# Attention output transposed, made of products with 32 stationary columns, with the diagonal inside the masked scores

## The edit

The output y is made transposed. What was the moving operand (v, or the state) is now the stationary one, in groups of 32 columns, and the masked scores (or r) stream through it, 128 columns at a time. The 384 columns of y are 12 groups, and group n goes to strip n % 4 of 32 PSUM partitions. A head has 48 columns, so the middle group of a pair of heads holds 16 of each; for it GpSimd copies v with zeros into `v_mid`. A tile has 12 products with the state and 16 with the scores. The diagonal of the scores now holds the diagonal term: GpSimd (ScalarE in the opening) writes it, and VectorE copies the scores above the diagonal over it. ScalarE takes y out of PSUM. The transposes, `y_tok`'s addition and GpSimd's product with v are gone. The update of the state is a slot of its own, and the loads of the first weights are issued by SyncE.

```diff
+G32 = 32
+GROUPS = DM // G32
+PAIR_GROUPS = PD // G32
+TAIL = D - G32
+VZ0 = KT * NT * P - PAIRS * 2 * G32
...
+INTRA = [[], []]
+for half in range(2):
+    mine = [PAIR_GROUPS * q + g for q in range(PAIRS) for g in ((0, 1), (1, 2))[half]]
+    for turn in range(2):
+        for strip in range(4):
+            INTRA[half].append([n for n in mine if n % 4 == strip][turn])
...
+        v_mid = x2T_flat[:, VZ0:]
+
+        def group_of(q, g):
+
+            n = PAIR_GROUPS * q + g
+            return n // 4, n % 4
...
-            return 5, 6, 5, 7
+                return (0, 1, 2, 4) if j % 2 else (5, 6, 7, 3)
+            return 5, 6, 7, 5
...
+            def v_middle(i, j):
+
+                if not (early(i) and j == 0):
+                    pool.wait_ge(yT_done, i)
+                pool.sem_inc(v_mid_begun, 1)
+                nc.gpsimd.tensor_copy(v_mid.rearrange("p (q b x) -> p q b x", q=PAIRS, x=TAIL)[:, :, 0:4:3],
+                                      rkv_of(i, j)[:, 2].rearrange("p (q b x) -> p q b x", q=PAIRS, x=TAIL)[:, :, 2:4]
+                                      ).then_inc(v_mid_ready, 1)
+
...
+            def diagonal(i, j):
+
                 pool.wait_ge(ruk_summed, i + 1)
-                nc.gpsimd.tensor_tensor(mine[:, 0].rearrange("p (h d) -> p h d", d=D),
-                                        mine[:, 2].rearrange("p (h d) -> p h d", d=D),
-                                        ruk[:].unsqueeze(2).to_broadcast([P, H, D]), ALU.mult).then_inc(dv_ready, 1)
-
+                pool.wait_ge(yT_done, i)
+                pool.sem_inc(diag_begun, 1)
+                for half in range(2):
+                    bonus = ruk[:, half * PAIRS:(half + 1) * PAIRS].unsqueeze(2).to_broadcast([P, PAIRS, C])
+                    nc.gpsimd.affine_select(out=attn[:, half], in_=bonus, compare_op=ALU.is_equal, fill=0.0, base=0,
+                                            pattern=[[0, PAIRS], [1, C]], channel_multiplier=-1).then_inc(diag_done, 1)
+
+            def tile(a, j, following=True):
+                i = a * J + j
+                diagonal(i, j)
+                v_middle(i, j)
+                if following:
+                    scale(i + 1, (j + 1) % J)
+                decayed_keys(i, j)
+                if following:
+                    products(i + 1, (j + 1) % J)
+
...
+            def diagonal(j):
+
+                act.wait_ge(ruk_summed, j + 1)
+                if j == 0:
+                    act.wait_ge(pool_ready, POOL_SETUP)
+                if j >= 2:
+                    act.wait_ge(yT_done, j - 1)
+                for half in range(2):
+                    for q in range(PAIRS):
+                        one = half * PAIRS + q
+                        last = nc.scalar.activation(attn_of(j, j)[half][:, q], ident[:], ACT.Copy,
+                                                    scale=ruk[:, one:one + 1])
+                    last.then_inc(diag_done, 1)
+
+            def yT_copy(a, j):
+
+                i = a * J + j
+                y_bank = banks_of(i, j)[2]
+                act.wait_ge(yT_done, i + 1)
+                if not early(i):
+                    act.wait_ge(xT_lo_done, a * KT)
+                nc.scalar.activation(yT[:, :, j * C:(j + 1) * C],
+                                     ps[:, y_bank, 0:DM].rearrange("p (k n) -> p k n", k=KT), ACT.Copy).then_inc(
+                                         yT_copied, 1)
             def xT_split(a):
+                act.wait_ge(yT_copied, (a + 1) * J)
                 for k in range(KT):
-                    act.wait_ge(xT_done, KT * a + k + 1)
-                    nc.scalar.activation(xT_hi[:, k], ps[:, XT_BANKS[k]], ACT.Copy).then_inc(xT_hi_done, 1)
+                    nc.scalar.activation(xT_hi[:, k], yT[:, k], ACT.Copy).then_inc(xT_hi_done, 1)
...
+            above = causal[:].bitcast(mybir.dt.int32)
+
             def mask(i, j):
                 dve.wait_ge(scores_done, i + 1)
-                if early(i):
-                    if j >= 2:
-                        dve.wait_ge(att_done, j - 1)
-                else:
-                    dve.wait_ge(att_done, i)
                 for half in range(2):
-                    nc.vector.tensor_tensor(attn_of(i, j)[half],
-                                            ps[:, banks_of(i, j)[half]].rearrange("p (q n) -> p q n", n=C),
-                                            causal[:].unsqueeze(1).to_broadcast([P, PAIRS, C]), ALU.mult).then_inc(
-                                                masked, 1)
+                    dve.wait_ge(diag_done, 2 * i + half + 1)
+                    dve.sem_inc(masks_begun, 1)
+                    nc.vector.copy_predicated(attn_of(i, j)[half], above.unsqueeze(1).to_broadcast([P, PAIRS, C]),
+                                              ps[:, banks_of(i, j)[half]].rearrange("p (q n) -> p q n", n=C)).then_inc(
+                                                  masked, 1)
             def sum_ruk(i, j):
                 dve.wait_ge(ruk_done, i + 1)
                 if not (early(i) and j == 0):
-                    dve.wait_ge(dv_ready, i)
-                nc.vector.reduce_sum(ruk[:], rkv_of(i, j)[:, 0].rearrange("p (h d) -> p h d", d=D), AX_X).then_inc(
+                    dve.wait_ge(diag_done, 2 * i)
+                nc.vector.reduce_sum(ruk[:].rearrange("p (a q) -> p q a", a=2),
+                                     rkv_of(i, j)[:, 0].rearrange("p (q a d) -> p q a d", a=2, d=D), AX_X).then_inc(
                     ruk_summed, 1)
-            def outputs(i, j):
-                _, _, y_bank, state_bank = banks_of(i, j)
+            def states(i, j):
+                state_bank = banks_of(i, j)[3]
                 dve.wait_ge(att_done, i + 1)
-                if not early(i):
-                    nc.vector.tensor_tensor(state[0:KR, j], state[0:KR, j], ps[0:KR, state_bank, 0:DM], ALU.add).then_inc(
-                        state_sum, 1)
-                dve.wait_ge(dv_ready, i + 1)
-                nc.vector.tensor_tensor(y_tok[:, j], ps[:, y_bank, 0:DM], rkv_of(i, j)[:, 0], ALU.add).then_inc(y_ready, 1)
                 if early(i):
...
-            scale(1)
-            mask(0, 0)
-            sum_ruk(0, 0)
-            for j in range(1, J):
-                mask(j, j)
+            for j in range(J):
                 if j + 1 < J:
                     scale(j + 1)
-                else:
-                    w1_lo(0)
-                outputs(j - 1, j - 1)
                 sum_ruk(j, j)
+                mask(j, j)
+                if j >= 1:
+                    states(j - 1, j - 1)
+            w1_lo(0)
+            xT_split(0)
+            states(J - 1, J - 1)
             for n in range(1, W1_EARLY):
                 w1_lo(n)
-            outputs(J - 1, J - 1)
-            xT_split(0)
...
-                mine, a, (_, _, y_bank, state_bank) = rk_of(i, j), attn_of(i, j), banks_of(i, j)
-                pe.wait_ge(masked, 2 * i + 2)
-                pe.wait_ge(ru_done, i + 1)
-                if not early(i):
-                    pe.wait_ge(state_ready, i)
-                elif j >= 2:
-                    pe.wait_ge(state_ready, j - 1)
+            def y_transposed(i, j):
+
+                mine, a, (_, _, y_bank, _) = rk_of(i, j), attn_of(i, j), banks_of(i, j)
+                v = rkv_of(i, j)[:, 2]
+                seen = set()
+
+                def add(q, g, w, x):
+                    k, strip = group_of(q, g)
+                    out_ap = ps[strip * G32:(strip + 1) * G32, y_bank, k * C:(k + 1) * C]
+                    first = strip not in seen
+                    seen.add(strip)
+                    return nc.tensor.matmul(out_ap, w, x, start=first, stop=True, skip_group_check=True)
+
                 if early(i):
+                    if j == 0:
+                        pe.wait_ge(k_decay_ready, 1)
+                    if j >= 2:
+                        pe.wait_ge(yT_copied, j - 1)
                     warm(y_bank, WARM_TILE)
-                for q in range(PAIRS):
-                    y = ps[:, y_bank, q * PD:(q + 1) * PD]
-                    if not early(i):
-                        nc.tensor.matmul(y, mine[0:KR, 0, q * C:(q + 1) * C], state[0:KR, j, q * PD:(q + 1) * PD],
-                                         start=True, stop=False, skip_group_check=True)
-                    for half in range(2):
-                        h = 2 * q + half
-                        nc.tensor.matmul(y[:, half * D:(half + 1) * D], a[half][:, q],
-                                         rkv_of(i, j)[:, 2, h * D:(h + 1) * D],
-                                         start=early(i), stop=True, skip_group_check=True)
+                else:
+                    pe.wait_ge(state_ready, i - J + 1)
+                    pe.wait_ge(yT_copied, i)
+                    for n in range(GROUPS):
+                        q, g = divmod(n, PAIR_GROUPS)
+                        add(q, g, state[0:KR, j, n * G32:(n + 1) * G32], mine[0:KR, 0, q * C:(q + 1) * C])
```

(133 more changed lines are left out.)

29 lines of the change are left out of this document (11 added, 18 removed).

## The program it belongs to

```python
# attention: B, H, S, D = 4, 8, 768, 48; all float32
state = np.zeros((B, H, D, D))
for t in range(S):
    kt, vt, rt = (k[:, :, t], v[:, :, t], r[:, :, t])
    cur = np.einsum('bhd,bhe->bhde', u[None] * kt, vt)
    y[:, :, t] = np.einsum('bhd,bhde->bhe', rt, state + cur)
    state = w[None, :, :, None] * state + np.einsum('bhd,bhe->bhde', kt, vt)
x = y.transpose(0, 2, 1, 3).reshape(B * S, H * D)          # 3072 x 384
h = np.maximum(x @ w_in, 0.0); x = h * h @ w_out           # w_in 384 x 2048, w_out 2048 x 384
h = x @ w_in2                                              # 384 x 1024
e = np.exp(h - h.max(-1, keepdims=True)); solu = h * e / (e.sum(-1, keepdims=True) + 1e-9)
out = ((solu - mean) / sqrt(var + 1e-6) * g_ln) @ w_out2   # mean, var of solu; w_out2 1024 x 384
```

## Baseline

| | before |
|---|---|
| median of 3 runs | 768.95 us |
| span of the profiled execution | 767.4 us |
| TensorE products (PE) busy | 757.1 us, 99% of the span |
| TensorE weight loads (PEld) busy | 655.5 us, 85% |
| VectorE (DVE) busy | 454.5 us, 59% |
| ScalarE (ACT) busy | 256.6 us, 33% |
| GpSimd (POOL) busy | 215.8 us, 28% |
| TensorE's share of the chain that ended last | 96% |
| idle time of TensorE from 140 to 480 us | none |
| mean granted clock of TensorE, 0 to 20 / 20 to 40 / 40 to 60 us | 0.86 / 0.50 / 0.87 |
| mean granted clock after 60 us | 1.00 |

### Profiler output for the unedited kernel

One profiled execution on the slowest core, in us unless ns is written; L12 is line 12 of the kernel. 1 busy time (PEld: TensorE's weight loads), 2 busy tenths in 40 slices (PEclk: granted clock), 3 DMA queues, 4 the chain that ended last, 5 costly groups with the idle time before them and its releaser, 6 DMA issues.

```text
span 767.4 us, 11418 instructions
## 1 busy us (share of the span) xinstructions
PE 757.1 (99%) x4150; PEld 655.5 (85%) x4150; DVE 454.5 (59%) x692; ACT 256.6 (33%) x393; POOL 215.8 (28%) x178
## 2 busy tenths in 40 slices
PE   7999999999999999999999999999999999999997
PEld 6988888888888888888888888888799999999997
DVE  6468885455545554554555544447676666667663
ACT  1133333311232223212232123344444444444443
POOL 6445550344405540344405510000021111112210
PEclk8589999999999999999999999999999999999999
DMA  7724421012201111022201101012000000000000
GB/s 202 240 58 119 115 72 51 1 52 75 81 0 51 51 51 51 0 60 76 69 0 51 51 0 56 0 32 79 0 22 22 21 21 21 21 21 21 21 31 32
DMA packets 13737, 38.29 MB, mean 50 GB/s; under 512 B 2192, under 2 KB 5392, under 8 KB 13712
## 3 DMA queue, kind: packets, MB, share of 16 engines
q1 hardware_dynamic: 11408, 31.67, 14.3%
q10 hardware_dynamic: 2304, 6.29, 2.7%
HBM read 33.23 MB, written 4.72 MB: 49 GB/s over the span
## 4 chain that ended last, share of the span: by engine, by line
PE 96%; DMA 1%; DVE 1%; POOL 1%; ACT 1%; issue 0%; POOLq 0%
PE ps L702 16%; PE ps L704 16%; PE ps L703 16%; PE ps L816 12%; PE ps L857 9%; PE ps L744 6%; PE ps L861 4%; PE ps L723 4%; PE ps L749 3%; PE ps L844 3%; PE ps L740 3%; PE ps L757 1%; PE ps L693 1%; PE ps L694 1%; PE ps L697 1%; DMA rkT<-rk 1%
## 5 line engine op out<-in xcount | busy, mean ns | idle before, releaser
L406 ACT ACTIVATE relu<-ps 128x512 f32<-128x512 f32 x96 | 57.4, 598 | 321.4 <-PE ps L704 315.3
L594 DVE TENSOR_TENSOR relu<-relu 128x512 f32<-128x512 f32 x96 | 81.5, 849 | 82.7 <-ACT relu L406 82.6
L702 PE MATMUL ps<-g_hi,wout_hi 128*128 128x512 f32 x270 | 109.9, 407 | 0.2 <-DVE g_lo L597 0.2
L704 PE MATMUL ps<-g_hi,wout_lo 128*128 128x512 f32 x270 | 105.7, 392 | 0.0
L703 PE MATMUL ps<-g_lo,wout_hi 128*128 128x512 f32 x270 | 105.2, 390 | 0.0
L702 PE MATMUL ps<-xT_hi,win_hi 128*128 128x512 f32 x270 | 105.1, 389 | 0.0
L704 PE MATMUL ps<-xT_hi,win_lo 128*128 128x512 f32 x270 | 105.1, 389 | 0.0
L703 PE MATMUL ps<-xT_lo,win_hi 128*128 128x512 f32 x270 | 105.1, 389 | 0.0
L597 DVE TENSOR_TENSOR g_lo<-relu,g_hi 128x512 fp32r<-128x512 f32 x96 | 89.9, 937 | 3.6
L816 PE MATMUL ps<-win_hi,xs 128*128 128x512 f32 x288 | 83.1, 397 | 0.0
L330 POOL TENSOR_TENSOR rkv<-rkv,ruk 128x384 f32<-128x384 f32 x22 | 25.8, 1173 | 196.7 <-DVE ruk L552 196.7
(11 more groups left out here) (137 smaller groups left out, 1314.4 us busy)
## 6 DMA issues: line engine op xcount, KB each, us to landing
rkv<-tok SPq DMA_DIRECT2D x22, 576.0 KB, 4.7
rkT<-rk SPq DMA_DIRECT2D x44, 192.0 KB, 3.3
out<-rkv SPq DMA_DIRECT2D x24, 192.0 KB, 1.9
x2T<-w_in ACTq DMA_DIRECT2D x8, 384.0 KB, 3.6
x2T<-w_out ACTq DMA_DIRECT2D x8, 384.0 KB, 3.7
rkT<-w_in SPq DMA_DIRECT2D x3, 512.0 KB, 3.9
rkT<-w_out SPq DMA_DIRECT2D x4, 384.0 KB, 3.3
x2T<-tok SPq DMA_DIRECT2D x2, 576.0 KB, 11.9
```

The lines of the kernel that those rows point to most:

```text
L406: nc.scalar.activation(relu[:], ps[:, HB0 + f % 2], ACT.Relu).then_inc(h_bank_free, 1)
L594: nc.vector.tensor_tensor(relu2[:], relu[:], relu[:], ALU.mult).then_inc(relu_free, 1)
L702: nc.tensor.matmul(out_ap, w_hi, x_hi, start=first, stop=False)
L704: return nc.tensor.matmul(out_ap, w_lo, x_hi, start=False, stop=last)
```

## Measured

New time over old: 0.9588, so faster.

The kernel after takes 736.43 us, the median of 4 runs (736.31 to 737.52), against 768.49 us for the kernel before beside it (767.65 to 770.48). The ratio is 0.9588, with a 95% interval of 0.9563 to 0.9613: 32 us less.

What follows compares the result with a forecast made beforehand. TensorE was taken to bound the kernel: +4 to +8 us over 20 block tiles, -2 us in the opening and zero for moved work gave about +3 us, 772 us, range 749 to 785.

Steps and rivals of the forecast that it cites:

- TensorE as the bound: Wherever the change acts: TensorE is never idle in the blocks with attention tiles, other engines have slack.
- the transposes' 0.305 us a tile: Blocks: the twelve transposes replaced took 1.22 us of a block, 0.305 us of a tile.
- the 20 tiles in the blocks: Five blocks: y's 28 new matmuls take 3.1 to 3.3 us a tile against 2.92 replaced, +4 to +8 us in all.
- the opening was put at 2 us less: Before the blocks: transposes go, but the first mask waits for the sum, its product and eight ScalarE copies: -2 us.
- two strips at a time, not four: Y's products in the blocks: two records of different strips run together, 28 x 0.107 = 3.0 us a tile before entry.
- Its stated way to the other side: Blocks: all four strips at once, 2.0 us a tile, 0.9 us less, ending near 749 us; no separate chance given.
- the 0.035 us a record: Y's 56 records of a tile in the blocks if four strips run at once: 56 x 0.035 = 2.0 us.
- its own 0.107 us: Y's products: estimated time of one record, from a transpose streaming 128 columns in 0.10 us; 56 in single file 6.0 us.
- the 0.1 to 0.3 us that it had guessed: Y's products in the blocks: time added to a tile for entering and leaving the narrow strips.
- about as much after: Opening: y's products of a tile, 3.48 us at the lower clock before, take about the same after the change.
- The transposes were put at 2.5 us in all: Opening: the transposes, 1.41 us for six, go, saving some 2.5 us in all.
- counted the work moved to other engines as zero: Outside the opening: mask, diagonal and copies move between engines with slack, costing zero.

## Looking back

### Why the prediction was wrong

The forecast was 772 us, 3 us slower than before, in a range of 749 to 785 us; the kernel takes 736.4 us, 32 us less than before. TensorE as the bound, and the transposes' 0.305 us a tile, were read rightly. Two terms were wrong, and the first decided: the 20 tiles in the blocks were put at 4 to 8 us more and gave 19.8 us less (20.6 us in blocks 1 to 4, less the 0.8 us by which block 0 grew), and the opening was put at 2 us less and gave 12.1 us less.

**The main cause, 20.6 of 31.8 us: the time of y's products in the blocks.** The prediction gave them 3.1 to 3.3 us a tile; they take 1.66 us, against 2.61 us before, and the transposes (0.305 us a tile) are gone on top. The step that failed was this: each fp32 product is two records, both need the same strip, so the second "must wait for the first, and what follows starts in order behind it"; two strips at a time, not four. The first half is true: the second record does wait, 0.109 us. The second half is false: three other strips start meanwhile, out of the order of the records, and a wave of four goes out every 0.109 us. With the same products all sent to one strip, the output took 6.24 us a tile and the kernel 829.8 us in its one run; so without strips that stream at once, the change would have been a loss of some 62 us (767.4 us for the kernel before beside it), not a gain of 32. With the products arranged so that two strips alternate, a tile took only 0.26 us more, and sorted strip by strip 0.72 us more, with products on the scores starting ahead of products on the state that the program has first.

The figure of two at a time came from the scores, one record every 0.052 us; but these have only two halves of rows to alternate between. The trace could not tell "two is the limit" from "there were only two", and the prediction took the first. Its stated way to the other side, four at once in 2.0 us a tile and 749 us, was the right mechanism, and too long: no row gives the 0.035 us a record that it took, while a quarter of its own 0.107 us would have been 0.027 us, or 1.5 us a tile. What was measured is 14 waves of 0.109 us, 1.53 us, and 0.13 us for entering and leaving the strips, at the low end of the 0.1 to 0.3 us that it had guessed for that.

The Trainium skill, in the page TensorE: Matmul & The Clock Gate, Part 3 (Packing small matmuls), says that products on different column groups run at the same time, as on row groups, with some 4 ns between one start and the next. The trace agrees that they overlap; its four records start within about 0.02 us, so at most some 7 ns apart. The same page says that matmuls start strictly in program order; the run sorted by strip disagrees, with a product on the scores at 178.29 us ahead of products on the state at 178.37 to 178.61 us, and the measurement decides.

**The opening, 12.1 us where 2 us were forecast.** The prediction took y's time in the opening over unchanged ("about as much after", 3.48 us a tile at the lower clock). Both parts of that failed. At the same lower clock the first tile's y took 1.87 us with its entry (17.03 to 18.90), not 3.28; and the clock didn't stay low: the kernel before ran at 0.50 of the clock from 20 to 40 us, the kernel after at 0.98 to 1.00, and the second tile's y took 1.01 us (22.25 to 23.26). The transposes were put at 2.5 us in all, from a row of six of them that its window cuts; all twelve take some 2.3 us, so that term was right.

Two runs part the clock from the strips. With the opening's y on one strip only, the clock was full from 19 us all the same and the first block started at 40.56 us: 5.5 us earlier than before, although y took even a little longer (3.6 us a tile against 3.3); the four strips gave the other 6.5 us. And the kernel before, with 16 wide products more in its opening, got the clock back at 24.6 us in its profiled execution and started its first block at 40.15 us. So somewhat over half of the opening's gain is the strips, and the rest is the clock with the transposes that left; these two were not parted. What brings the clock back stays open: before it rose, TensorE had streamed 128 columns a record in place of 48 in the one run, and had made more products of 512 columns in the other, but nothing was run that isolates this. In the kernel before the moment differs from run to run, and its times spread over 10 us with the granted clock. Its best run, 759.92 us at a mean clock of 0.993, is still 23.5 us slower than the kernel after, so most of the gain doesn't hang on the clock.

**What the gain lost, about 6 us.** Block 0 should have become 5.2 us shorter like the others and became 0.8 us longer. TensorE idles in it 4.4 us (82.50 us busy of 86.93): 2.2 us for VectorE's low parts of x, 1.2 us for GpSimd's scaled r and k, 0.8 us for a mask. Idle time is counted only from the modelled end of a product, though; by the distance between starts the same waits cost more. The three products on the low parts of x show it:

```profile
36.11 0.49 PE L788 MATMUL ps<-xT_lo,win_hi 128*128 128x512 f32 x1 [0.41 <-DVE xT_lo L667]
37.52 0.50 PE L788 MATMUL ps<-xT_lo,win_hi 128*128 128x512 f32 x1 [0.92 <-DVE xT_lo L667]
38.93 0.50 PE L788 MATMUL ps<-xT_lo,win_hi 128*128 128x512 f32 x1 [0.91 <-DVE xT_lo L667]
```

From the product ahead of them (35.30) to the one behind (39.27) it is 3.97 us, where four products 0.227 us apart take 0.91: 3.0 us lost. The scaled r and k cost 1.3 us in the same way, and the waits ahead of two updates of the state, the longer of which is the mask's, 1.3 us: 5.6 of the 6.1 us by which block 0 is longer than block 1. The prediction counted the work moved to other engines as zero, which held in blocks 1 to 4 (no idle time of TensorE from 121 to 444 us) and failed right after the opening, where a TensorE that is now faster finds the others late.

The low parts are late also because VectorE needs 4.96 us for the three of them. In the block after, with the same operands, it needs 1.89 us (timeline of VectorE):

```profile
33.91 4.96 DVE L667 TENSOR_TENSOR xT_lo<-yT,xT_hi 128x512 fp32r<-128x512 f32 x3 [0.65 <-ACT xT_hi L485]
...
119.27 1.89 DVE L667 TENSOR_TENSOR xT_lo<-yT,xT_hi 128x512 fp32r<-128x512 f32 x3
```

Both inputs are in SBUF in both rows, so that alone isn't the reason. What differs is GpSimd: it works beside the first row (a multiplication of 3.23 us from 32.28 us on and two more up to 38.33 us) and not at all beside the second. Of the 18 such subtractions of the kernel after, the 15 without GpSimd's work beside them take 0.68 to 0.69 us each, the three with it 2.15, 1.49 and 1.48 us. In the kernel before one input was in PSUM, and the first two of the three, which lay wholly beside GpSimd's work, took 0.69 and 0.68 us. In the run with one strip in the opening, one that began 0.04 us ahead of GpSimd's instruction took 0.69 us, and the next, begun under that instruction, 1.51 us. So the slow ones are those that begin with GpSimd already at work and both inputs in SBUF; no run puts the source back in PSUM in the kernel after, so that this would cure it is not shown.

### What to carry to other kernels

Where a product with few stationary columns can be spread over the four column strips, count it in waves of four, not in single products, also in fp32 with its two records: 28 such products took 1.66 us here, in one strip 6.24 us. Interleaving the strips in the program is best, but TensorE makes up for most of a bad order. When a trace shows two things at a time, ask first whether there were more than two that could have run; and where a stretch runs at half the clock, don't take its durations over into the forecast before asking whether the change also alters what TensorE does in it. Where a stage ends 12 us earlier, look at what VectorE and GpSimd will then be doing side by side: here that went with some 3 us lost in the first block.

### What the hardware showed that was not expected

- Records of TensorE's products start out of program order when their strips differ: in the run sorted by strip, a product with the scores started 0.3 us ahead of the last records of those with the state, all of which the program has first (178.29 against 178.61 us).
- In one strip a record of 128 streamed columns starts every 0.109 us, and in four strips four do. Entering and leaving the narrow strips costs some 0.13 us a tile (1.66 us against 14 waves of 0.109).
- The same opening can run at either clock in the same program: the kernel before took 759.92 us at a mean granted clock of 0.993 and 769.94 us at 0.977. The kernel after fell to half the clock too, at 13.4 us, at the end of its pause of 3.6 us, and was back at 20.2 us in its profiled execution.
- The opening of the kernel after isn't safe from a second fall either. From 26 to 32 us TensorE was as little busy in it (3.21 of 6 us) as in the run with its opening sorted by strip (3.23 of 6 us); the clock stayed full in the first and fell at 33.0 us in the second, ahead of the wait of 2.01 us there. Two of the runs that left the opening as it is fell as well, at 33.0 and at 38.4 us.
- A subtraction of VectorE of 128 x 512 elements with both inputs in SBUF took 0.68 to 0.69 us with GpSimd at rest and 1.48 to 2.15 us where GpSimd was already at work as it began.
